# Thirteen low-half subtractions move from VectorE to GpSimd, and a column maximum moves behind the rational step

**Profile.** The page is one execution under the profiler, slowest core; times in us unless marked ns, Lnnn a source line. Parts: engine busy times, 40 slices in busy tenths (PEclk is TensorE's granted clock), DMA queues, the critical chain, the costliest instruction groups (busy, mean ns, idle before and its releaser), DMA issues.

```text
span 923.0 us, 19468 instructions
## 1 busy us (share of the span) xinstructions
PE 887.4 (96%) x7420; PEld 680.3 (74%) x7420; DVE 673.9 (73%) x1466; ACT 577.3 (63%) x1127; POOL 83.0 (9%) x101
## 2 busy tenths in 40 slices
PE   6799998899999999999999999999999999999997
PEld 5477876677777777777777777777777777777664
DVE  5689889989786778777867787778677766664332
ACT  3698889777665666566656665666565655553442
POOL 0501200001010101010101010101010000000000
PEclk9899999999999999999999999999999999999999
DMA  9992531243223222323232223222314100000001
GB/s 256 282 300 87 148 95 38 86 116 106 70 64 92 57 73 58 91 58 72 60 92 58 73 59 91 58 70 61 91 46 79 47 24 1 4 12 12 1 24 23
DMA packets 159917, 72.39 MB, mean 78 GB/s; under 512 B 93840, under 2 KB 149712, under 8 KB 159824
## 3 DMA queue, kind: packets, MB, share of 16 engines
q1 hardware_dynamic: 159536, 71.14, 29.0%
q10 hardware_dynamic: 288, 0.00, 0.0%
HBM read 53.48 MB, written 17.57 MB: 77 GB/s over the span
## 4 chain that ended last, share of the span: by engine, by line
PE 81%; DVE 10%; issue 4%; ACT 2%; DMA 2%; SPq 1%; POOL 0%; DVEq 0%; ACTq 0%; POOLq 0%
PE psum L810 19%; PE psum L812 18%; PE psum L811 18%; PE psum L908 6%; PE psum L910 6%; PE psum L909 6%; PE psum L787 3%; PE psum L738 2%; DVE w_lo L1331 2%; DVE temps L1375 1%; DVE temps L1382 1%; DMA temps<-moe_w_in 1%; ACT temps L1063 1%; DVE score L1261 1%; SPq L410 1%
## 5 line engine op out<-in xcount | busy, mean ns | idle before, releaser
L810 PE MATMUL psum<-late,w_hi 128*128 128x256 f16 x576 | 157.8, 274 | 3.9 <-issue 3.2
L810 PE MATMUL psum<-g,w_hi 128*128 128x256 f16 x576 | 157.5, 273 | 3.3 <-issue 2.2
L810 PE MATMUL psum<-x_hi,w_hi 128*128 128x256 f16 x576 | 157.8, 274 | 0.1
L811 PE MATMUL psum<-late,w_hi 128*128 128x256 f16 x576 | 157.8, 274 | 0.0
L812 PE MATMUL psum<-late,w_lo 128*128 128x256 f16 x576 | 157.7, 274 | 0.0
L811 PE MATMUL psum<-g,w_hi 128*128 128x256 f16 x576 | 157.6, 274 | 0.0
L812 PE MATMUL psum<-g,w_lo 128*128 128x256 f16 x576 | 157.5, 273 | 0.0
L811 PE MATMUL psum<-x_lo,w_hi 128*128 128x256 f16 x576 | 157.2, 273 | 0.0
L812 PE MATMUL psum<-x_hi,w_lo 128*128 128x256 f16 x576 | 157.1, 273 | 0.0
L1375 DVE SCALAR_TENSOR_TENSOR temps<-temps,small 128x512 f32<-128x512 f32 x72 | 55.0, 763 | 89.0 <-ACT temps L1063 89.0
L908 PE MATMUL psum<-w_hi,late 128*128 128x512 f16 x288 | 109.2, 379 | 3.2 <-DVE final L1458 2.0
(11 more groups left out here) (152 smaller groups left out, 1793.5 us busy)
## 6 DMA issues: line engine op xcount, KB each, us to landing
prob_rows<-prob SPq DMA_DIRECT2D x49, 256.0 KB, 2.0
late<-moe_w_in SPq DMA_DIRECT2D x13, 512.0 KB, 5.9
temps<-prob_rows SPq DMA_DIRECT2D x100, 64.0 KB
probT<-prob_rows SPq DMA_DIRECT2D x96, 64.0 KB
v_in<-v SPq DMA_DIRECT2D x19, 256.0 KB, 5.7
out<-final SPq DMA_DIRECT2D x16, 256.0 KB, 2.2
late<-moe_w_out SPq DMA_DIRECT2D x7, 512.0 KB, 6.7
w_hi<-moe_w_out SPq DMA_DIRECT2D x6, 512.0 KB, 6.4
```

The lines of the kernel that those rows point to most:

```text
L810: pe.matmul(out_ap, ws[0], ms[0], start=first, stop=False, skip_group_check=True)
L811: pe.matmul(out_ap, ws[0], ms[1], start=False, stop=False, skip_group_check=True)
```

**Starting point.**

| what | us |
|---|---|
| time, median of 3 executions | 926.07 (924.82 to 926.24) |
| the profiled execution's own time | 924.82 |
| its span | 923.0 |
| TensorE (PE) busy | 887.4 (96%) |
| VectorE (DVE) busy | 673.9 (73%) |
| ScalarE (ACT) busy | 577.3 (63%) |
| GpSimd (POOL) busy | 83.0 (9%) |

**Computes.**

```python
# q, k, v: (4, 8, 576, 64)
rel = pos[:, None] - pos[None, :]
scores = scale * q @ k.T + slopes * -abs(rel)      # only 0 <= rel < 128, else -1e9
attn = softmax(scores) @ v                         # (2304, 512) after the heads are joined
h = x @ w_in                                       # x = attn; 512 -> 2048
P = a[0] + a[1] * h + a[2] * h2 + a[3] * h3        # h2 = h * h, h3 = h2 * h
Q = 1.0 + np.abs(b[0]) * np.abs(h) + np.abs(b[1]) * h2
x = (P / (Q + 1e-06)) @ w_out                      # 2048 -> 512
h = x @ w_in2                                      # 512 -> 2048
g = np.where(h > 0.0, h, np.exp(np.minimum(h, 0.0)) - 1.0)
return g @ w_out2                                  # 2048 -> 512
```

**Change tried.** For steps 0 to 12, the subtraction that makes the low half of the activation is done by GpSimd, at the head of its stage, with a semaphore of its own (`g1_early`). From step 13 on it stays on VectorE with `g1_ready`, which now counts from there. Besides, in stages 4 and 8 `column_norms` runs after `rational` instead of before it, right ahead of `top_scales`. VectorE's `low1`, which is unchanged, is called in its `else` branch (s >= 14) only.

```diff
--- before.py
+++ after.py
@@ -309,7 +309,7 @@
         denom, logd, rough = sem("denom"), sem("logd"), sem("rough")
         poly, newton, g1_full = sem("poly"), sem("newton"), sem("g1_full")
         g1_high, g1_used = sem("g1_high"), sem("g1_used")
-        g1_ready = sem("g1_ready")
+        g1_early, g1_ready = sem("g1_early"), sem("g1_ready")
         y_act, y_dve = sem("y_act"), sem("y_dve")
         y_peaked, y_out, y_back, y_scaled = sem("y_peaked"), sem("y_out"), sem("y_back"), sem("y_scaled")
         x2_high, x2_ready = sem("x2_high"), sem("x2_ready")
@@ -387,7 +387,10 @@
 
         def wait_g1(engine, n):
 
-            engine.wait_ge(g1_ready, n + 1)
+            if n < LATE - 1:
+                engine.wait_ge(g1_early, n + 1)
+            else:
+                engine.wait_ge(g1_ready, n + 2 - LATE)
 
         early = [u for u in range(UNITS) if scaled_early(u)]
 
@@ -646,7 +649,13 @@
                 pool.tensor_tensor(heads, heads, q_scale.unsqueeze(2).broadcast_to([P, PAIRS, P]),
                                    ALU.mult).then_inc(q_scaled, 1)
 
+            def low1(n):
+                pool.wait_ge(g1_high, n + 1)
+                pool.tensor_tensor(g1[n % 2][1], d1[n % 2], g1[n % 2][0], ALU.subtract).then_inc(g1_early, 1)
+
             for s in range(FIRST, FIRST + UNITS):
+                if 1 <= s < LATE:
+                    low1(s - 1)
                 for e in range(2):
                     if s == BOUND_AT[e][0] - 1:
                         bound_part(e, 0)
@@ -1490,8 +1499,6 @@
                     if s < 0:
                         for w, n in pieces[:1]:
                             piece_low(w, n)
-                    if s >= 1:
-                        low1(s - 1)
                     if s >= 0:
                         polynomial(s)
                         if 2 in tops_at(s):
@@ -1519,13 +1526,11 @@
                         magnitudes()
                     if s in BOUND_AT[0][:2]:
                         bound_step(0, BOUND_AT[0].index(s))
-                    for n in tops_at(s):
-                        if n >= 4:
-                            column_norms(n)
                     if s >= 0:
                         rational(s)
                     for n in tops_at(s):
                         if n >= 4:
+                            column_norms(n)
                             top_scales(n)
                     if s in BOUND_AT[1]:
                         bound_step(1, BOUND_AT[1].index(s))
```

**Predicted.** VectorE was taken to bound most overlapped stages before about 175 us, TensorE the rest. Gains of 1.0 us early, 0 between and 2.5 us late gave 926.1 - 3.5 = 922.6 us, range 920.4 to 925.0.

**Outcome.** The kernel now needs 0.51% more time.

Over the runs on the same chips, the changed kernel took 930.05 us (median of 6, 929.66 to 931.26) against 925.56 us (median of 6, 924.68 to 926.24) for the kernel before: 4.5 us slower; the ratio, which is estimated from the single executions and not from the two medians, is 1.0051, with a 95% interval from 1.0038 to 1.0064. Its profiled execution took 930.27 us, with a span of 928.4 us. About 0.85 us of the 5.4 us between the two spans is there before the first changed instruction, and stays unexplained. One execution of the kernel before took 2731.51 us, in the slow state; all medians and ratios here are of the fast ones.

The account below looks back on a forecast made before the run.

Parts of the forecast that it names:

- VectorE bounds most of the stages before 175 us: Fourteen overlapped stages before about 175 us: VectorE nearly full, 9.83 and 9.82 of 10 us in two late windows.
- GpSimd, being idle, takes the work over without a new wait: 13 subtractions go to idle GpSimd; the low half is ready about a stage before its matmul, no new wait.
- the length of the subtraction on GpSimd, 1.04 us: A GpSimd operation of the moved subtraction's shape was taken to last about 1.04 us.
- The moved column maximum: Moving the column maximum lets the rational step go first, worth 0 to 0.5 us.
- The strongest way to the other side: GpSimd and VectorE block each other at memory, 13 x 0.2 us, or bounds delay VectorE: about 927 us; slower 0.05.
- The part with the bounds: Bound steps queued behind the subtraction on GpSimd make VectorE wait, some 2 us in those handshakes.
- The sum of 3.5 us: Total gain expected from the early and late stages: 926.1 - 3.5 = 922.6 us.
- 1.0 us in the early stages: Three early VectorE-bound stages: VectorE gives up 1.8 us, of which 1.0 is kept.
- nothing between: Between the early and late VectorE-bound stages TensorE is full, so the gain is 0.
- 2.5 us in the late ones: Five stages from about 129 to 175 us: VectorE gives up 3.0 us, of which about 2.5 is kept.
- The 5.4 us that the prediction read for the subtraction: Subtraction as a link in the chain of waits: 0.60 us each, some nine times, 3.3% of about 165 us.
- as the prediction had allowed for: ScalarE nearly full too, 9.97, 9.87 and 9.64 of 10 us in windows, so not all 5.4 us comes back.

**Why the prediction was wrong.**

The prediction was 922.6 us, 3.5 us faster; the kernel became 4.5 us slower.

**The main cause has two parts of about equal size, and each was measured alone: GpSimd's subtractions hold up VectorE instructions at the shared memory (SBUF), and TensorE stands still for a column maximum that comes later.** With only the thirteen subtractions moved to GpSimd the kernel took 2.35 us longer than before (927.59 against 925.24 us). With only the column maximum moved behind the rational step it took 2.2 us longer (927.46 us). Together that is 4.55 us, and the whole change cost 4.5 us. Each of the two has an interval about 2 us wide (0.9 to 2.6 and 0.6 to 3.2 us); the traces agree with the split, for by the end of the overlapped stages the two kernels are 2.5 and 2.3 us late, and the whole change 4.9 us.

**VectorE bounds most of the stages before 175 us: right.** Its busy time stayed at 9.83 and 9.86 of 10 us in late windows, and what was added to it there came out in the time. Where the GpSimd work was added without taking anything off VectorE, the kernel became 8.4 us slower.

**The step that failed: GpSimd, being idle, takes the work over without a new wait.** No engine waited at a semaphore for the low half from GpSimd; so far the step was right. But GpSimd, though idle, was not independent. A GpSimd subtraction and a VectorE instruction that reads two operands from SBUF ran one after the other. GpSimd waited for the one that was running (up to 0.9 us: 2.07 us instead of 1.16), and VectorE's next one waited for the whole of GpSimd's: 1.65 us instead of 0.68. So VectorE saved 0.60 us per subtraction and lost up to 0.97, mostly a net loss of 0.3 to 0.4 us in a stage that it bounds. The prediction took the length of the subtraction on GpSimd, 1.04 us, from another instruction at its median; it measured 1.16 us at the least and 1.54 at the median. The Trainium skill states this mechanism ("SBUF — State Buffer", section "Who interferes with whom"): GpSimd's only SBUF ports are VectorE's second pair, a VectorE instruction with two SBUF inputs contends with a GpSimd one that reads SBUF, and one of them is blocked for the whole instruction of the other. The traces agree, with up to 0.97 us as the price of one block here.

**That this contention is the cause was shown by taking it away.** With GpSimd's subtraction started a little later, beside VectorE instructions with an operand in PSUM, the same move took 924.15 us instead of 927.59. One small VectorE instruction, an addition to two numbers, was still blocked, 0.62 instead of 0.16 us. With that instruction left out on both sides, the move made the kernel 4.3 us faster (918.50 against 922.84 us). Nearly free of contention the move is thus worth some 4 us, measured in the kernel without that instruction, and it was the contention that turned this into a loss of 2.35 us.

**The moved column maximum, taken as worth 0 to 0.5 us: wrong in sign.** The prediction saw that the rational step could go first, and did not ask who waits for the maximum. TensorE does: it spreads the maximum over the partitions and works in order. Behind the three instructions of the rational step, some 2.1 us, the maximum came after TensorE had reached that point, and TensorE stood still for 1.0 and 1.7 us in the two stages when this was changed alone (1.3 and 2.1 us in the whole change). In the kernel before, TensorE's matmul never waited there: in the first of the two stages the maximum was ready at 92.1 us and used at 93.06 us, in the second at 124.45 and 124.71 us. Both slacks, 1.0 and 0.3 us, are less than the 2.1 us by which it was moved. VectorE had not been waiting for the Gram matrix either, so there was nothing to gain.

**The strongest way to the other side was named with the right mechanism and a price too small.** Anything slower by over 0.2% had a chance of 0.05. This way had the two engines holding each other up for 0.2 us each of thirteen times, and 2 us from small sums for bounds, which would queue behind the subtractions on GpSimd and make VectorE wait, about 927 us. The hold-up was up to 0.97 us against 0.60 saved. The moved subtractions alone gave 927.6 us; that this is near 927 is luck, since the sum that led there had other terms. The part with the bounds did not occur: VectorE's waits in the changed kernel, from 50 to 176 us, have none for GpSimd.

**The sum of 3.5 us was near what the move gives without the contention, 4.3 us.** The prediction had 1.0 us in the early stages, nothing between, and 2.5 us in the late ones; the traces of the two kernels without the small instruction have 1.5, 0.5 and 2.1 us. The 5.4 us that the prediction read for the subtraction from the chain of waits was not all to be had before stage 14: ScalarE set one late stage (8.18 us, with VectorE idle for 0.44 us), as the prediction had allowed for.

**What to carry to other kernels.**

Before work goes from VectorE to GpSimd, list what VectorE runs at that moment: here a GpSimd instruction of 1.16 us held up a VectorE instruction with two SBUF operands for up to 0.97 us, and the work moved was worth only 0.60. The contention is inside the busy times, so look for instructions of one shape with different lengths, and try to start the GpSimd work beside VectorE instructions that take one of their operands from PSUM. When the order of two steps on one engine is changed, look at who reads the one that goes later, and at the slack it has: here 1.0 and 0.3 us of slack against 2.1 us of delay.

**What the runs showed of the hardware.**

The trace of the kernel before had the sign of it, in the few places where both engines met. GpSimd's scaling instruction of one shape (128x512) took from 1.04 to 1.93 us, the longest one beside a VectorE instruction with two SBUF operands, and VectorE's addition to two numbers took 0.52 us instead of 0.16 beside another. From its timeline:

```profile
38.73 1.26 DVE L1331 SCALAR_TENSOR_TENSOR w_lo<-temps,small,w_hi 128x1024 f16<-128x1024 f32 x1
38.96 1.93 POOL L601 TENSOR_TENSOR prob<-prob,small 128x512 f32<-128x512 f32 x1 [0.55 <-DVE small L1274]
...
43.15 1.04 POOL L601 TENSOR_TENSOR prob<-prob,small 128x512 f32<-128x512 f32 x1 [0.25 <-DVE small L1274]
43.70 0.52 DVE L1273 TENSOR_SCALAR small<-small 128x2 f32<-128x2 f32 x1 [0.63 <-ACT prob L1005]
```

Which VectorE instructions are blocked depends on their operands, down to a size of two. In the last stage in which the changed kernel has a GpSimd subtraction, it ran beside these, and none of them is longer than elsewhere:

```profile
171.59 1.16 POOL L654 TENSOR_TENSOR g<-temps,g 128x512 f16<-128x512 f32 x1 [6.00 <-ACT g L1088]
171.96 0.27 DVE L1443 TENSOR_REDUCE small<-final 128x1 f32<-128x128 f32 x1
172.27 0.15 DVE L1243 TENSOR_SCALAR small<-small 128x1 int32<-128x1 int32 x1
172.46 0.15 DVE L1244 TENSOR_SCALAR small<-small 128x1 f32<-128x1 f32 x1
```

The reduction with one SBUF operand and the `tensor_scalar` on 128x1 were free of it, and so was a reciprocal on 128x2 (0.16 us, with the small addition ahead of it left out), while a `tensor_scalar` on 128x2 was held up for 0.46 us (0.62 instead of 0.16) when the GpSimd subtractions started later. The first two rest on the one stage shown. The Trainium skill has a reason for the last ("VectorE: DVE Perf Modes", section "Mode 2×_2P — use both read ports for one tensor"): an instruction of this kind, with its single source and its destination in SBUF, can use both read ports when its outermost dimension larger than one is even (or odd and equal on both sides). The traces fit that as far as they go: the one with two elements is blocked, and the one with a single element, which has no such dimension, isn't. Which mode an instruction ran in is not in them.
